# Attention values with v as the loaded operand in tiles 4 to 11

**Profile.** How to read it: one execution, slowest core, us unless ns; L and a number is a source line. 1 busy time by engine, 2 the same in 40 slices (tenths; PEclk the granted TensorE clock), 3 DMA queues, 4 the chain that set the end, 5 groups by cost and what they waited for, 6 DMA issues and landing times.

```text
span 600.0 us, 8515 instructions
## 1 busy us (share of the span) xinstructions
PE 588.9 (98%) x2950; PEld 498.5 (83%) x2950; DVE 304.3 (51%) x716; ACT 244.7 (41%) x540; POOL 250.4 (42%) x246
## 2 busy tenths in 40 slices
PE   8899999999999999989999999999999999999997
PEld 7888888888888888878888887888888888888886
DVE  6689699577878997543220116862221323231012
ACT  4677575665657564424544445221111111111100
POOL 5853576868586776547667766200000000000000
PEclk9999999999999999999999999999999999999999
DMA  8751656466454623223554544210210112010001
GB/s 179 171 119 43 180 136 155 110 142 152 113 142 105 159 72 93 84 70 115 149 152 138 145 144 122 85 57 1 83 59 0 70 48 83 9 71 0 1 0 71
DMA packets 107836, 57.42 MB, mean 96 GB/s; under 512 B 54676, under 2 KB 96148, under 8 KB 107796
## 3 DMA queue, kind: packets, MB, share of 16 engines
q1 hardware_dynamic: 103280, 55.07, 34.5%
q10 hardware_dynamic: 4516, 1.84, 1.1%
HBM read 50.59 MB, written 9.44 MB: 100 GB/s over the span
## 4 chain that ended last, share of the span: by engine, by line
PE 91%; DVE 4%; ACT 2%; DMA 1%; issue 1%; POOL 1%; ACTq 0%; DVEq 0%
PE ps L749 27%; PE ps L750 27%; PE ps L751 27%; PE ps L851 5%; PE ps L816 2%; PE ps L829 1%; PE ps L771 1%; ACT probs L1155 1%; DMA k_raw<-in_k 1%; DVE probs L1428 1%; POOL w_lo_a L665 1%; DVE recip L1494 1%; DMA stage<-in_moe_w_ch 1%; DVE x L1701 0%; DVE qT_lo L1454 0%
## 5 line engine op out<-in xcount | busy, mean ns | idle before, releaser
L665 POOL TENSOR_TENSOR w_lo_a<-stage,w_hi_a 128x512 fp32r<-128x512 f32 x94 | 124.5, 1345 | 32.9 <-ACT w_hi_a L1106 32.2
L749 PE MATMUL ps<-xT_hi,w_hi_a 128*128 128x512 f32 (+1 forms) x240 | 93.7, 390 | 1.9 <-DVE hT_lo L1542 1.7
L1684 DVE SCALAR_TENSOR_TENSOR hT_lo<-ps,hT_hi 128x512 fp32r<-128x512 f32 x36 | 24.9, 692 | 137.3 <-ACT hT_hi L1292 137.3
L751 PE MATMUL ps<-xT_hi,w_lo_a 128*128 128x512 f32 (+1 forms) x240 | 93.4, 389 | 0.0
L750 PE MATMUL ps<-xT_lo,w_hi_a 128*128 128x512 f32 (+1 forms) x240 | 93.4, 389 | 0.0
L749 PE MATMUL ps<-w_hi_a,hT_hi 128*128 128x512 f32 x232 | 92.4, 398 | 0.0
L751 PE MATMUL ps<-w_hi_a,hT_lo 128*128 128x512 f32 x232 | 90.5, 390 | 0.0
L750 PE MATMUL ps<-w_lo_a,hT_hi 128*128 128x512 f32 x232 | 90.5, 390 | 0.0
L1292 ACT ACTIVATE hT_hi<-ps 128x512 fp32r<-128x512 f32 x36 | 21.5, 598 | 168.1 <-PE ps L751 168.1
L1446 DVE STREAM_TRANSPOSE probsT<-probs 32x256 f32<-32x256 f32 (+1 forms) x212 | 70.5, 333 | 8.4 <-ACT probs L1155 5.6
L1155 ACT ACTIVATE probs<-probs,neg_max 128x256 f32<-128x256 f32 (+1 forms) x96 | 46.4, 485 | 32.9 <-DVE neg_max L1428 32.8
(11 more groups left out here) (144 smaller groups left out, 1028.7 us busy)
## 6 DMA issues: line engine op xcount, KB each, us to landing
stage<-in_moe_w_ch SPq DMA_DIRECT2D x120, 256.0 KB, 2.9
vt<-in_v SPq DMA_DIRECT2D x12, 256.0 KB, 3.3
q_blk<-q_laid SPq DMA_DIRECT2D x12, 256.0 KB, 4.0
x_spill<-xc SPq DMA_DIRECT2D x12, 256.0 KB, 2.1
out<-x SPq DMA_DIRECT2D x12, 256.0 KB, 2.1
q_laid<-in_q SPq DMA_DIRECT2D x48, 32.0 KB, 2.7
k_laid<-in_k SPq DMA_DIRECT2D x48, 32.0 KB, 2.8
xc<-k_laid SPq DMA_DIRECT2D x12, 128.0 KB, 3.1
```

The lines of the kernel that those rows point to most:

```text
L665: nc.gpsimd.tensor_tensor(w_lo(u), stage[:, u % 3, :], w_hi(u).bitcast(F32), ALU.subtract).then_inc(split, 1)
L749: pe.matmul(dst, a_hi, b_hi, start=first, stop=False)
L751: return pe.matmul(dst, a_lo, b_hi, start=False, stop=last)
L1684: V.scalar_tensor_tensor(hT_lo[:, f % 2, :], ps[:, H2_BANK + f % 2, :], 0.0, hT_hi[:, f % 2, :].bitcast(F32), ALU.max, ALU.subtract).then_ ...
```

**Starting point.**

- time before, median of 3 runs: 600.49 us (598.6 to 601.51)
- the profiled execution, time and span: 601.83 us, 600.0 us
- TensorE matmul busy: 588.9 us (98%)
- TensorE weight load busy: 498.5 us (83%)
- VectorE, ScalarE, GpSimd busy: 304.3, 244.7, 250.4 us
- the chain that ended last: PE 91%, DVE 4%, ACT 2%, DMA 1%, issue 1%, POOL 1%
- 77 to 262 us of 185.00: PE, DVE, ACT, POOL busy: 185.00, 145.89, 111.33, 128.94 us
- granted TensorE clock: 1.00

**Reference program.**

```python
scores = q @ k.T / sqrt(D) + bias              # keep: key < 8, or 0 <= row - key < 96
a = exp(scores - max);  a = a / (sum(a) + 1e-9)
x = a @ v                                      # (2, 8, 768, 64) -> (2, 768, 512)
xn = (x - mean(x)) / sqrt(var(x) + 1e-6) * g_ln
x = x + relu(xn @ w_ch1) @ w_ch2               # 512 -> 2048 -> 512
u = x + (relu(x.T @ w_tok1) @ w_tok2).T        # 768 -> 256 -> 768
out = u + relu(u @ w_ch1') @ w_ch2'            # 512 -> 1536 -> 512
```

**Change tried.** For tiles 4 to 11 the value product has its operands exchanged: the 64 columns of a head of v are the loaded operand and the 128 columns of the turned probabilities the moving one. The result stands in PSUM with the head's columns on the partitions and the rows of the tile along the free axis. VectorE transposes it in 32x32 blocks into x's place; four DMAs write it to memory with the blocks put in their places, one DMA brings it back, and ScalarE scales it by the reciprocal sums, head by head. The centring of such a tile comes two steps later than before, the last x turn one step later, and within a round the turn of q, k or x comes after half of the outward product and the scores. Tiles 0 to 3 are as before.

```diff
--- before.py
+++ after.py
@@ -110,6 +110,7 @@
         q_laid = nc.dram_tensor("q_laid", (T, 2, GLOB, H, LANES, GLOB), F32, kind="Internal").ap()
         k_laid = nc.dram_tensor("k_laid", (T, 2, GLOB, H, LANES, GLOB), F32, kind="Internal").ap()
         x_spill = nc.dram_tensor("x_spill", (CT, P // GLOB, GLOB, P // GLOB, P), F32, kind="Internal").ap()
+        o_spill = nc.dram_tensor("o_spill", (TT - CT, P, C), F32, kind="Internal").ap()
         dense_x = nc.dram_tensor("dense_x", (B, H, T, P, D), F32, kind="Internal").ap()
 
         w_hi_a = sb("w_hi_a", [P, RING, UNIT], F32R)
@@ -193,7 +194,7 @@
             n, j = g // PAIRS, g % PAIRS
             if g >= ALONE:
 
-                kind, n = ("x", n - 1) if j == (2 if g < STEPS else 1) else ("", 0)
+                kind, n = ("x", n - 1) if j == 2 else ("", 0)
             elif 1 <= g < PAIRS:
                 kind, n = ("q", 2) if g == 3 else ("", 0)
             elif g >= ALONE - 5:
@@ -258,6 +259,9 @@
         v_patched = sem("v_patched")
         sums_guarded = sem("sums_guarded")
         recip_ready = sem("recip_ready")
+        o_turned = sem("o_turned")
+        o_spilled = sem("o_spilled")
+        o_placed = sem("o_placed")
         x_ready = sem("x_ready")
         stats_ready = sem("stats_ready")
         moments_ready = sem("moments_ready")
@@ -550,8 +554,19 @@
 
                 return min((g + 1) // 2, AHEAD) if g < ALONE else min(AHEAD + 2 * (g - ALONE), UNITS1)
 
+            def spill_out(n):
+
+                sp.wait_ge(o_turned, n - CT + 1)
+                strips = o_spill[n - CT].rearrange("(i r) (a b c) -> b r a i c", r=GLOB, a=KC, c=GLOB)
+                for b in range(LANES):
+                    sp.dma_start(strips[b], x[b * GLOB:(b + 1) * GLOB, n, :].rearrange("p (a i c) -> p a i c", a=KC, c=GLOB)
+                                 ).then_inc(o_spilled, 16)
+
             for u in range(len(units)):
 
+                for n in range(CT, TT):
+                    if u == unit_at(PAIRS * (n + 1) + 1) + 1:
+                        spill_out(n)
                 for n in range(1, TT):
                     for kind, load in (("k", load_k), ("q", load_q)):
 
@@ -727,7 +742,7 @@
                     window(g // PAIRS + 1)
                 if g == 0:
                     penalties(pen, dist_of_window, halves[1])
-                if g % PAIRS == 0 and PAIRS <= g <= STEPS:
+                if g % PAIRS == 0 and PAIRS <= g <= PAIRS * CT or g % PAIRS == 2 and PAIRS * (CT + 1) < g <= STEPS + 2:
                     replace_tile(g // PAIRS - 1)
                 if g < ALONE:
                     if g % 2 == 0 and g < 2 * AHEAD:
@@ -837,13 +852,27 @@
                 if pair == 0:
                     pe.wait_ge(v_loaded[n % 3], 16 * (n // 3 + 1))
                     last = n - 2 if n < CT else n - 1
-                    if last >= 0:
+                    if n > CT:
+
+                        pe.wait_ge(o_turned, n - CT)
+                    elif last >= 0:
 
                         pe.wait_ge(x_ready, last + 1)
                     if n >= 1:
 
                         pe.wait_ge(v_patched, n)
                 m = 1 if i == 0 else 2
+                if n >= CT:
+
+                    for j in range(2 - m, 2):
+                        tile = n - 1 + j
+                        for a in range(2):
+                            h = 2 * pair + a
+                            mm = pe.matmul(ps[a * D:(a + 1) * D, O_BANK, pair * P:(pair + 1) * P],
+                                           vt[:, tile % 3, h * D:(h + 1) * D], probsT[:, g % 2, 2 * a + j, :],
+                                           start=j == 2 - m, stop=j == 1)
+                    mm.then_inc(pv_done, 1)
+                    return
                 for a in range(2):
                     h = 2 * pair + a
                     for j in range(2 - m, 2):
@@ -989,14 +1018,14 @@
                 if g % 2 == 0 and ALONE + 1 < g <= STEPS:
                     values(g - 2)
                     values(g - 1)
+                outward1(r - 1, range(CT // 2))
+                if g + 1 < STEPS:
+                    scores(g + 1)
                 if extra_of(g)[0] and g < STEPS + PAIRS:
                     if last_extra > 0:
                         wait_extra(last_extra)
                     extra(g)
                     last_extra = g
-                outward1(r - 1, range(CT // 2))
-                if g + 1 < STEPS:
-                    scores(g + 1)
                 outward1(r - 1, range(CT // 2, CT))
 
             def mlp_chunk(L, c, par, ahead):
@@ -1102,7 +1131,7 @@
                         act.wait_ge(one.o_done, c * (NF1 - 1) + pos // 2)
                 elif u >= WIDE:
 
-                    act.wait_ge(x_ready, TT)
+                    act.wait_ge(o_turned, TT - CT)
                 nc.scalar.copy(w_hi(u), stage[:, u % 3, :]).then_inc(hi_split, 1)
 
             def copy_q(n, bank):
@@ -1165,6 +1194,19 @@
                 nc.scalar.copy(probsT[:, g % 2, kept, :],
                                ps[:, t_bank(g), :].rearrange("p (n q) -> p n q", n=4)[:, kept, :]
                                ).then_inc(probsT_ready, 1)
+
+            def place_out(n):
+
+                act.wait_ge(o_spilled, 16 * LANES * (n - CT + 1))
+                act.dma_start(x[:, n, :], o_spill[n - CT]).then_inc(o_placed, 16)
+
+            def scale_out(n):
+                act.wait_ge(o_placed, 16 * (n - CT + 1))
+                act.wait_ge(recip_ready, n + 1)
+                for h in range(H):
+                    head = x[:, n, h * D:(h + 1) * D]
+                    c = nc.scalar.activation(head, head, ACT.Copy, scale=recip[:, n % 2, h:h + 1])
+                c.then_inc(x_ready, 1)
 
             def patch_v(n):
 
@@ -1256,8 +1298,8 @@
 
                     copy_turned(g)
                     exponents(g + 1)
-                if r:
-                    extra(g)
+                if g % PAIRS == 1 and CT <= g // PAIRS - 1 < TT:
+                    place_out(g // PAIRS - 1)
                 if g % PAIRS == 1 and T <= g // PAIRS + 1 < TT:
                     q_hi(g // PAIRS + 1)
                     k_hi(g // PAIRS + 1)
@@ -1265,8 +1307,12 @@
                     patch_v(g // PAIRS - 1)
                 for _ in range(splits_in(r)):
                     split_hi(next(units))
+                if r:
+                    extra(g)
                 if 0 < r < STEPS - ALONE - 1:
                     exponents(g + 1)
+                if g % PAIRS == 1 and CT <= g // PAIRS - 1 < TT:
+                    scale_out(g // PAIRS - 1)
                 if r % NF1 == 2:
 
                     act.wait_ge(newton_step, 5 * (r // NF1) + 1)
@@ -1494,6 +1540,9 @@
                 V.tensor_scalar(recip[:, n % 2, :], sums[:, n % 2, :], 1e-9, None, ALU.add).then_inc(sums_guarded, 1)
                 dve.wait_ge(sums_guarded, n + 1)
                 V.reciprocal(recip[:, n % 2, :], recip[:, n % 2, :]).then_inc(recip_ready, 1)
+                if n >= CT:
+                    V.transpose(x[:, n, :], ps[:, O_BANK, :]).then_inc(o_turned, 1)
+                    return
                 dve.wait_ge(recip_ready, n + 1)
                 V.tensor_tensor(x[:, n, :].rearrange("p (h d) -> p h d", h=H),
                                 ps[:, o_bank(n), :].rearrange("p (h d) -> p h d", h=H),
@@ -1649,11 +1698,11 @@
                         k_lo(g // PAIRS + 1)
                     if g % PAIRS == 0 and g <= STEPS:
                         finish_tile(g // PAIRS - 1)
-                    extra(g)
+                    if g % PAIRS == 2 and CT <= g // PAIRS - 1 < TT:
+                        center_tile(g // PAIRS - 1)
                     if g + 1 < STEPS:
                         add_bias(g + 1)
-                    if g % PAIRS == 0 and g <= STEPS:
-                        center_tile(g // PAIRS - 1)
+                    extra(g)
                 if not pool_has(r):
                     relu_lo(r)
                 if r % NF1 == 3:
```

**Effect.** Change in run time: +1.6%.

The changed kernel takes 610.29 us (median of 5 runs, 609.52 to 610.7) against 600.57 us before (5 runs, two more than in the table): ratio 1.0156, 95% interval 1.0142 to 1.0169, so 9.7 us slower. The profiled execution spans 608.9 us against 600.0.

What follows compares the result with a forecast made beforehand. TensorE was taken as the bound, busy throughout between 77 and 262 us. The sum was 600.5 - 1.5 (tile 11's wait) + 1 (0.5 us lost twice) = 600 us, with nothing for the exchange; range 585 to 606.

Steps and rivals of the forecast that it cites:

- The exchange of operands: TensorE's value products: an fp32 column costs twice an fp32r one, so moving 128 takes about today's load time; stream hardly shortens.
- The rival in which the load alone sets the pace, 586 us: TensorE's value products: pace halves, saving 12.8 of 25.5 us, giving 586 us; all faster outcomes together had chance 0.42.
- The rest is mostly off the path: VectorE's equal-size transpose, eight small scalings a tile on ScalarE (about 60% busy) and the memory trip mostly leave the end unmoved.
- 0.5 us twice: Turned x ready barely before the next chunk: 1.4 us of outward product covers a 1.3 us chain, perhaps 0.5 us lost twice.
- The wait of 1.71 us before the hidden block of tile 11's step: Tile 11: centring no longer stands ahead of the hidden block's low half, so most of the 1.71 us goes; 1.5 us credited.
- The trip through memory: Write to memory and load back for x: a step of some 7 us for each leg, so mostly off the path.

**Why the prediction was wrong.**

The forecast was 600 us, range 585 to 606; measured were 610.29 us, outside the range on the slow side.

**The main cause.** TensorE's turn of each tile from 4 on (its transpose, by matmuls) now comes in the same step as VectorE's centring of that tile, and waits for it: eight waits, 12.8 us, where there were none before. Moving the turn of six of the eight tiles one step later, and nothing else of the change, brought the kernel from 610.29 to 601.27 us and left 3.8 us of these waits. Two parts of the change make the centring end late. One is its new place in VectorE's order, two steps later: with only the order of the change put into the kernel before, it took 608.35 us against 600.29, and with the centring alone back in its old place 604.82 us, so the late centring costs 3.5 us. The other is ScalarE: with one scaling in place of eight the changed kernel took 602.45 us and waited 4.4 us before the turn.

**The exchange of operands: wrong.** The prediction took an fp32 column to cost twice an fp32r one, from the shortest durations of single records (217 ns at 64 columns, 221 and 270 ns at 128), and concluded that the stream would hardly shorten. But sixteen records, the value products of two steps, which took 1.70 us of the stream, now took 1.02 us, and the exchange alone made the kernel 6.4 us faster (593.91 against 600.29 us). The step that failed is reading a pace off durations: the trace models a matmul's end, and a median of 275 ns stayed 273 ns while the distance of starts within the sixteen fell by half, from 0.108 to 0.055 us a record. Only the distance of starts tells. By that measure a column costs an fp32 record no more than an fp32r one: products of 512 fp32r columns start 0.227 us apart, which makes 0.057 us for 128 columns (an estimate), and an fp32 record with 128 columns took 0.055 us. The Trainium skill, page "TensorE: Matmul & The Clock Gate", section "LDWEIGHTS (loading the stationary operand)", gives the load's time by its columns alone; its formula comes to an estimate of 107 ns for 128 and 53 ns for 64. The trace agrees nearly, with 0.108 and 0.055 us a record. Whether the 64 loaded or the 128 moved columns set the new pace, these runs do not show, since both come to nearly the same.

**The rival in which the load alone sets the pace, 586 us: right in the pace, wrong in the saving.** It took half of the 25.5 us that fifteen sixteens fill, 12.8 us. The pace did fall by half, but each sixteen saved 0.59 us, 8.9 us in all, since its two ends got longer: the first record starts 0.32 us behind the matmul before it, not 0.23 us, and the next matmul 0.20 us behind the last record, not 0.08 us. Alone the exchange saved 6.4 us: a sixteen gave 0.51 us there, and the products of tile 4, two of the fifteen sixteens, gave nothing that the traces show.

**"The rest is mostly off the path": the step that made the range fail.** ScalarE was indeed only about 60% busy, and the trip to memory and back had a step of some 7 us for each leg. Both were true and beside the point. What had to be asked is at which place in each engine's order the last link of the chain now stands, and when TensorE asks for it. The prediction looked at this only at the chunks' ends and priced it at 0.5 us twice; for the other tiles it put the wait at nothing, and it measured 12.8 us over all eight. In fact the eight scalings stand behind ScalarE's splits and exponents and take 2 us; the centring stands behind VectorE's low half of k, which took 3.4 us at tile 7, and took 1.6 us itself in the median where it had taken 0.8; and TensorE arrives at the turn in that very step. At the end of the second chunk ScalarE's copy of the turned tile, moved behind its splits, was mis-sized too: in the kernel before with only the turn and its copy moved it cost 4.5 us, not 0.5, since the split in front of it waited for its weights and the clock fell after the stall. In the changed kernel the same rounds lost 2.6 us.

**The wait of 1.71 us before the hidden block of tile 11's step: right in kind.** It went, as forecast. It was given back two rounds later as 1.05 us of the same kind, since the same work now stands before a later block.

**The trip through memory: right that it costs little.** Without it the changed kernel took 608.52 us instead of 610.29 us, and the intervals of the two overlap.

The exchange alone (-6.4), the order alone (+8.1) and seven of the eight scalings (+7.8) add up to 9.5 of the 9.7 us. That agreement is not a proof: both losses act on the same wait, and one later turn takes 9.0 us off both together. The changed kernel with one scaling, which keeps the new order, is 8.5 us slower than the exchange alone (602.45 against 593.91 us), near the 8.1 us of the order in the kernel before; the eight scalings with the old order were not tried. Nor was the exchange with the old order, a scaling on VectorE's side and the blocks put right.

**What to carry to other kernels.**

When a change makes the chain of a tile longer, write down for each engine which operations stand ahead of the new link in that engine's order, and in which step the bound engine asks for the result; a link in a half-idle engine, behind its other work and in the step of its use, is on the path. Give the consumer one more step before blaming the new work: here one line gave back 9.0 of the 16.4 us by which the change was slower than the exchange alone. And cost short matmuls by the distance of their starts, and by the columns they load as well as those they move.

**What the runs showed of the hardware.**

- An fp32 product is two records. With 128 columns loaded and 64 moved the records of a row of them start 0.108 us apart, with 64 loaded and 128 moved 0.055 us on average; with both ends of a sixteen counted up to the next matmul it is 0.106 and 0.064 us. The load of 128x128 shows 192 ns and that of 128x64 137 ns.
- In the changed kernel the granted clock fell to its lower level 1.9 us into a standstill of TensorE of 2.6 us (83.8 to 86.4 us), and stayed there for 3.4 us. The prediction had no term for this. In the kernel with the order and the early centring the same followed one gap of 2.5 us between two starts (276.72 to 279.26 us), of which 2.14 us is shown as the wait. But in the kernel with the order alone a wait of 2.62 us at the same place did not do it: its mean granted clock is 1.000. So the length of the gap alone does not decide.
- ScalarE takes 0.33 us for a scaling of 128x64, and eight in a row take 2.0 us, as much as three and a half casts of 128x512 (0.57 us each in a pair of 1.14 us).
- VectorE's centring of 128x512 took 0.75 us where GpSimd was idle, and 1.79 us beside GpSimd's low half of q. But with one scaling in place of eight four centrings took 0.75 us while GpSimd worked on its low halves of w and q, so its being busy is not enough. No run here separates the two engines.
